# Splitting a pair's keys once, stacked over one another, with a block-diagonal shared query tile and transfers in SBUF

**Profiler page.** How to read it: one execution, slowest core, us unless ns; L and a number is a source line. 1 busy time by engine, 2 the same in 40 slices (tenths; PEclk the granted TensorE clock), 3 DMA queues, 4 the chain that set the end, 5 groups by cost and what they waited for, 6 DMA issues and landing times.

```text
span 678.6 us, 11212 instructions
## 1 busy us (share of the span) xinstructions
PE 670.3 (99%) x4192; PEld 660.4 (97%) x4192; DVE 433.6 (64%) x591; ACT 416.7 (61%) x747; POOL 460.3 (68%) x454
## 2 busy tenths in 40 slices
PE   7999999999999999999999999999999999999998
PEld 6999999999999999999999999999999999999998
DVE  5889898988989856512798056215993364137961
ACT  4888797887879876644554466345554565354541
POOL 5887977878797547675764766666666666666653
PEclk9999999999999999999999999999999999999999
DMA  7734627173461233443443454544444644434432
GB/s 160 175 83 111 143 51 192 25 170 86 108 151 43 81 96 109 129 129 115 140 125 110 140 172 129 134 125 123 126 125 121 175 124 136 128 101 147 125 100 88
DMA packets 42150, 82.34 MB, mean 121 GB/s; under 512 B 6448, under 2 KB 9072, under 8 KB 42096
## 3 DMA queue, kind: packets, MB, share of 16 engines
q1 hardware_dynamic: 39568, 78.90, 43.8%
q10 hardware_dynamic: 2528, 2.72, 1.2%
HBM read 79.20 MB, written 2.40 MB: 120 GB/s over the span
## 4 chain that ended last, share of the span: by engine, by line
PE 95%; ACT 2%; DMA 2%; DVE 1%; SPq 0%; issue 0%; PEldq 0%
PE ps L787 21%; PE ps L789 21%; PE ps L788 21%; PE ps L750 11%; PE ps L737 10%; PE ps L727 6%; PE ps L728 6%; DMA ident<-in_eye 1%; ACT big_hi L418 1%; ACT prob L422 1%; DVE big_lo L581 1%; DMA k_raw<-in_kT 0%; DVE prob L700 0%; PE ps L859 0%; ACT w_hi L412 0%; DVE prob L574 0%
## 5 line engine op out<-in xcount | busy, mean ns | idle before, releaser
L388 POOL TENSOR_TENSOR w_lo<-k_raw,w_hi 128x512 fp32r<-128x512 f32 x204 | 267.7, 1320 | 160.5 <-ACT w_hi L412 160.4
L412 ACT CAST w_hi<-k_raw 128x512 fp32r<-128x512 f32 x204 | 125.2, 619 | 135.1 <-PE ps L789 120.7
L787 PE MATMUL ps<-xt_hi,w_hi 128*128 128x384 f32 x480 | 161.4, 336 | 0.0
L788 PE MATMUL ps<-xt_lo,w_hi 128*128 128x384 f32 x480 | 160.4, 334 | 0.0
L789 PE MATMUL ps<-xt_hi,w_lo 128*128 128x384 f32 x480 | 160.4, 334 | 0.0
L574 DVE TENSOR_SCALAR_CACHE_REDUCE prob<-ps 128x1152 f32<-128x1152 f32 x72 | 97.6, 1356 | 24.8 <-PE ps L728 22.0
L787 PE MATMUL ps<-big_hi,w_hi 128*128 128x384 f32 x336 | 113.3, 337 | 0.0
L789 PE MATMUL ps<-big_hi,w_lo 128*128 128x384 f32 x336 | 113.0, 336 | 0.0
L788 PE MATMUL ps<-big_lo,w_hi 128*128 128x384 f32 x336 | 112.9, 336 | 0.0
L418 ACT CAST big_hi<-ps 128x512 fp32r<-128x512 f32 (+1 forms) x144 | 89.0, 641 | 37.9 <-PE ps L737 36.9
L581 DVE TENSOR_TENSOR big_lo<-ps,big_hi 128x512 fp32r<-128x512 f32 (+1 forms) x144 | 102.2, 750 | 2.8 <-ACT big_hi L418 1.7
(11 more groups left out here) (65 smaller groups left out, 933.7 us busy)
## 6 DMA issues: line engine op xcount, KB each, us to landing
k_raw<-in_w_stream SPq DMA_DIRECT2D x204, 256.0 KB, 2.7
k_raw<-in_kT SPq DMA_DIRECT2D x30, 288.0 KB, 4.5
q_raw<-in_qT SPq DMA_DIRECT2D x30, 288.0 KB, 5.5
v_raw<-in_v SPq DMA_DIRECT2D x16, 288.0 KB, 5.7
out_x<-prob ACTq DMA_DIRECT2D x12, 192.0 KB, 3.5
inv_wide<-inv_rows SPq DMA_DIRECT2D x8, 144.0 KB, 4.1
inv_wide<-inv_rows SPq DMA_DIRECT2D x8, 128.0 KB, 3.7
inv_rows<-row_cols SPq DMA_DIRECT2D x32, 1.1 KB
```

What stands on the lines that cost most here:

```text
L388: g.tensor_tensor(w_lo[:, s, :], w_raw[:, s, :], w_hi[:, s, :].bitcast(F32), ALU.subtract).then_inc(w_ready.sem, 1)
L412: a.copy(w_hi[:, s, :], w_raw[:, s, :]).then_inc(whi_ok.sem, 1)
L787: mm(dst, wh, hi_of(k), start=first and n == 0, stop=False)
L788: mm(dst, wh, lo_of(k), start=False, stop=False)
```

**Starting point.**

| | before |
|---|---|
| median of 3 runs | 681.44 us (680.71 to 682.34) |
| profiled execution, its own time | 680.52 us |
| span of the profile | 678.6 us |
| TensorE busy | 670.3 us, 99% |
| VectorE, ScalarE, GpSimd busy | 433.6, 416.7, 460.3 us |
| granted TensorE clock | 1.00 of full speed |
| chain that ended last | TensorE 95%, ScalarE 2%, DMA 2%, VectorE 1% |

**Computes.**

```python
def _attn_ref(q, k, v) -> np.ndarray:
    B, H, S, D = q.shape                                  # 2, 8, 1152, 64
    q_pool = q.reshape(B, H, S // 2, 2, D).mean(axis=3)
    scores = np.matmul(q_pool, k.transpose(0, 1, 3, 2)) / np.sqrt(D)
    scores = scores - np.max(scores, axis=-1, keepdims=True)
    attn = np.exp(scores)
    attn = attn / (np.sum(attn, axis=-1, keepdims=True) + 1e-09)
    return np.matmul(attn, v)
# x = softplus(attn @ w_in) @ w_out, then RMS norm, SiLU gate and a second MLP
```

**Change tried.** The two heads of a pair are loaded one over the other into the 128 partitions of one `k_raw` buffer and split at once into `kk_hi` and `kk_lo`, which lie in the space of the MLPs' weight tiles. The shared tile's queries stand as blocks on the diagonal of `qs_hi` and `qs_lo`, and its scores are made of `kk_hi` and `kk_lo` by three matmuls per block of 384. The other tiles use `kt` as before; SyncE fills it by two transfers within SBUF per head (`spread_keys`), of which head 0's follow the split and head 1's also wait for the last tile of the pair before. Keys are loaded once instead of twice. The keys of the very first head are still split by ScalarE and VectorE.

```diff
@@ -77,8 +76,11 @@
         v_raw = sb("v_raw", [P, 2, KB, D])
         kt = sb("kt", [P, 2, S], F32R)
         q_sum = sb("q_sum", [P, Q])
-        qt_hi = sb("qt_hi", [P, 2, QW], F32R)
-        qt_lo = sb("qt_lo", [P, 2, QW], F32R)
+        qt_hi = sb("qt_hi", [P, 2, FULL * P], F32R)
+        qt_lo = sb("qt_lo", [P, 2, FULL * P], F32R)
+
+        qs_hi = sb("qs_hi", [P, P], F32R)
+        qs_lo = sb("qs_lo", [P, P], F32R)
         vv = sb("vv", [P, 2, KB, 2 * D], F32R)
         prob = sb("prob", [P, NP * S])
         big_hi = sb("big_hi", [P, 2 * KB * Q], F32R)
...
@@ -102,6 +104,10 @@
         tiny = sb("tiny", [P, 1])
 
 
+        kk_hi = w_hi[:, :, :].rearrange("p s c -> p (s c)")[:, 0:S]
+        kk_lo = w_lo[:, :, :].rearrange("p s c -> p (s c)")[:, 0:S]
+
+
         w_raw = k_raw[:, :, :].rearrange("p a c -> p (a c)")[:, 0:WR * WT].rearrange("p (s c) -> p s c", s=WR)
         q_space = q_raw[:, :, :, :].rearrange("p a b c -> p (a b c)")
 
...
@@ -184,10 +190,13 @@
         gain_in = ch("gain_in")
         q_in, k_in, v_in = ([ch(f"{x}_in{par}") for par in range(2)] for x in "qkv")
         k0_in, q0_in, q1_in, first_hi, first_lo = (ch(x) for x in ("k0_in", "q0_in", "q1_in", "first_hi", "first_lo"))
-        k1_in = ch("k1_in")
-        first_in, first_split, first_apart = k_in[0].also(), first_lo.also(), first_lo.also()
+        k1_in, k2_in = ch("k1_in"), ch("k2_in")
+        k_first = [x.also() for x in (k0_in, k1_in, k2_in)]
+        first_split, first_apart = first_lo.also(), first_lo.also()
         raw_free = ch("raw_free")
         kq_ready, kq_free = ch("kq_ready"), ch("kq_free")
+        k_split, kt_in = ch("k_split"), [ch(f"kt_in{par}") for par in range(2)]
+        kt_free, kt_done, k_apart = kq_free.also(), kt_in[1].also(), k_split.also()
         q_done = kq_ready.also()
         v_ready, v_free = ch("v_ready"), ch("v_free")
         v_done = v_ready.also()
...
@@ -241,19 +250,34 @@
             def queries(g):
                 return qT[g * D:(g + 1) * D, :].rearrange("p (a q) -> p a q", a=2)
 
-            def load_keys(b, h, par):
-                sp.wait_ge(raw_free.sem, raw_free.more())
-                g = b * H + h
-                for half in (slice(0, D), slice(D, P)):
-                    sp.dma_start(k_raw[half, par, :], kT[g * D:(g + 1) * D, :]).then_inc(k_in[par].sem, 16)
-
-            def load_rest(b, h, par):
-                g = b * H + h
+            def load_keys(i):
+
+                for h in range(2):
+                    g = 2 * i + h
+                    if g > 0:
+                        sp.dma_start(k_raw[h * D:(h + 1) * D, i % 2, :], kT[g * D:(g + 1) * D, :]).then_inc(k_in[i % 2].sem, 16)
+
+            def load_rest(i, par):
+                if i > 0:
+                    sp.wait_ge(raw_free.sem, raw_free.more())
+                g = 2 * i + par
                 for half in (slice(0, D), slice(D, P)):
                     sp.dma_start(q_raw[half, par, :, :].rearrange("p a q -> p (a q)"),
                                  qT[g * D:(g + 1) * D, :]).then_inc(q_in[par].sem, 16)
                 sp.dma_start(v_raw[:, par, :, :].rearrange("p j d -> p (j d)"),
                              v[g * P:(g + 1) * P, :]).then_inc(v_in[par].sem, 16)
+
+            def spread_keys(i, par):
+
+                if par == 0:
+                    sp.wait_ge(k_split.sem, k_split.more())
+                else:
+                    if i == 0:
+                        sp.wait_ge(k_split.sem, k_split.more())
+                    sp.wait_ge(kt_free.sem, kt_free.more(2))
+                mine = slice(par * D, (par + 1) * D)
+                sp.dma_start(kt[0:D, par, :].bitcast(F32), kk_hi[mine, :].bitcast(F32)).then_inc(kt_in[par].sem, 16)
+                sp.dma_start(kt[D:P, par, :].bitcast(F32), kk_lo[mine, :].bitcast(F32)).then_inc(kt_in[par].sem, 16)
 
             def store_inverse(i):
 
...
@@ -278,21 +302,20 @@
                     sp.wait_ge(wraw_free.sem, wraw_free.more())
                 sp.dma_start(w_raw[:, s, :], w_stream[row * P:(row + 1) * P, :]).then_inc(wraw_in[s].sem, 16)
 
-            sp.sem_inc(raw_free.sem, 1)
-            for b in range(B):
-                for i in range(H // 2):
-                    if b * NF + i >= 2:
-                        store_inverse(b * NF + i - 2)
-                    if b == 0 and i == 0:
-                        load_first()
-                    else:
-                        load_keys(b, i * 2, 0)
-                    if b * NF + i >= 2:
-                        spread_inverse(b * NF + i - 2)
-                    if b > 0 or i > 0:
-                        load_rest(b, i * 2, 0)
-                    load_keys(b, i * 2 + 1, 1)
-                    load_rest(b, i * 2 + 1, 1)
+            load_first()
+            load_keys(0)
+            load_rest(0, 1)
+            for i in range(1, PAIRS):
+                spread_keys(i - 1, 1)
+                if i >= 2:
+                    store_inverse(i - 2)
+                load_keys(i)
+                if i >= 2:
+                    spread_inverse(i - 2)
+                load_rest(i, 0)
+                load_rest(i, 1)
+                spread_keys(i, 0)
+            spread_keys(PAIRS - 1, 1)
             store_inverse(PAIRS - 2)
             spread_inverse(PAIRS - 2)
             sp.wait_ge(raw_free.sem, raw_free.more())
...
@@ -310,12 +333,13 @@
             def hi(dst, src):
                 return g.tensor_scalar(dst, src, 1.0, 1.0, ALU.mult, ALU.mult)
 
-            def split_q(par, dst, src, last=True):
-                g.tensor_tensor(q_sum[:, src], q_raw[:, par, 0, src], q_raw[:, par, 1, src], ALU.add).then_inc(pool_self.sem, 1)
+            def split_q(par, hi_q, lo_q, src, rows=slice(0, P), last=True):
+                q = q_sum[rows, src]
+                g.tensor_tensor(q, q_raw[rows, par, 0, src], q_raw[rows, par, 1, src], ALU.add).then_inc(pool_self.sem, 1)
                 pool.wait_ge(pool_self.sem, pool_self.more())
-                hi(qt_hi[:, par, dst], q_sum[:, src]).then_inc(pool_self.sem, 1)
+                hi(hi_q, q).then_inc(pool_self.sem, 1)
                 pool.wait_ge(pool_self.sem, pool_self.more())
-                low = g.tensor_tensor(qt_lo[:, par, dst], q_sum[:, src], qt_hi[:, par, dst].bitcast(F32), ALU.subtract)
+                low = g.tensor_tensor(lo_q, q, hi_q.bitcast(F32), ALU.subtract)
                 if last:
                     low.then_inc(kq_ready.sem, 1)
                     pool.wait_ge(q_done.sem, q_done.more())
...
@@ -323,15 +347,27 @@
                     low.then_inc(pool_self.sem, 1)
                     pool.wait_ge(pool_self.sem, pool_self.more())
 
-            def split_k(par):
-                pool.wait_ge(kq_free.sem, kq_free.more())
-                pool.wait_ge(k_in[par].sem, k_in[par].more(2 * 16))
-                hi(kt[:, par, :], k_raw[:, par, :]).then_inc(pool_self.sem, 1)
+            def split_tiles(par, t0, t1):
+                cols = slice(t0 * P, t1 * P)
+                split_q(par, qt_hi[:, par, cols], qt_lo[:, par, cols], cols)
+
+            def split_tail(par, last):
+                rows = slice(par * D, (par + 1) * D)
+                split_q(par, qs_hi[rows, rows], qs_lo[rows, rows], slice(FULL * P, Q), rows, last)
+
+            def split_keys(i):
+
+                if i == 0:
+                    for came in k_first:
+                        pool.wait_ge(came.sem, came.more(16))
+                    pool.wait_ge(k_in[0].sem, k_in[0].more(16))
+                else:
+                    pool.wait_ge(kt_done.sem, kt_done.more(2 * 16))
+                    pool.wait_ge(k_in[i % 2].sem, k_in[i % 2].more(2 * 16))
+                hi(kk_hi, k_raw[:, i % 2, :]).then_inc(pool_self.sem, 1)
                 pool.wait_ge(pool_self.sem, pool_self.more())
-                low = slice(D, P)
-                g.tensor_tensor(kt[low, par, :], k_raw[low, par, :], kt[low, par, :].bitcast(F32), ALU.subtract).then_inc(pool_self.sem, 1)
-                pool.wait_ge(pool_self.sem, pool_self.more())
-                pool.wait_ge(q_in[par].sem, q_in[par].more(2 * 16))
+                g.tensor_tensor(kk_lo, k_raw[:, i % 2, :], kk_hi.bitcast(F32), ALU.subtract).then_inc(k_split.sem, 1)
+                pool.wait_ge(k_apart.sem, k_apart.more())
 
             def split_v(par):
                 pool.wait_ge(v_free.sem, v_free.more())
...
@@ -357,29 +393,33 @@
                 first = i == 0
                 if i >= 2:
                     x_norm(i - 2)
+                pool.wait_ge(kq_free.sem, kq_free.more())
                 if first:
-                    pool.wait_ge(kq_free.sem, kq_free.more())
-                    k_in[0].more(16)
                     pool.wait_ge(q0_in.sem, q0_in.more(2 * 16))
                 else:
-                    split_k(0)
+                    split_keys(i)
                 if i >= 2:
                     x_lo(i - 2)
+                if not first:
+                    pool.wait_ge(q_in[0].sem, q_in[0].more(2 * 16))
```

(46 more changed lines are left out.)

**Effect.** About level: a run takes 0.18% less time than it did.

| | before | after |
|---|---|---|
| median, 12 runs each | 681.21 us (680.36 to 682.71) | 679.83 us (678.16 to 682.03) |
| ratio, 95% interval | | 0.9982 (0.9974 to 0.999) |
| profiled execution, its own time | 680.52 us | 679.88 us |
| span | 678.6 us | 678.1 us |
| GpSimd busy | 460.3 us | 434.2 us |

What follows compares the result with a forecast made beforehand. TensorE was taken to bound the attention stage, a pair of heads repeating every 29.6 us. The sum was 681.4 - 4.2 = 677.2 us, with 677.3 likeliest and a range of 676.2 to 680.0.

Steps and rivals of the forecast that it cites:

- 24 x 0.176 = 4.2 us off TensorE: Shared tile's score matmuls: nine instead of twelve, three fewer per pair over eight pairs, 0.176 us each, saving 4.2 us.
- No give-back at the next wait: Behind the shared tile: VectorE's maximum and the next tile move forward by the whole 0.53 us.
- The slack is about half a microsecond, more if the queue is empty: First head's key transfers: landed at 91.8 us at worst, wanted at 92.88, or 92.35 once the tile before is shorter.
- The second head's transfers have some five tiles of room: Key transfers within SBUF for each pair's second head: some five tiles of room before they are needed.
- GpSimd drops one key split of 3.9 us per pair: GpSimd's work in the attention stage: one key split fewer per pair, 3.9 us each.
- The way to end slower: SBUF transfers 2 us longer than loads; TensorE waits about 1.5 us at seven pair starts, 10.5 in all: 687.7 us.

**Why the prediction missed.**

**Main cause.** The change was forecast to save 4.2 us and saved 1.4, or 1.8 by the ratio of a second measurement. Pairs of heads are counted from 0 here. The seven pairs from pair 1 on gave what was counted: from the first tile of pair 1 to the start of the last tile it is 203.96 us before and 200.34 after, 3.6 us less. Most of that was taken back at the beginning, by TensorE waiting for keys that were still being transferred within SBUF: the entry into pair 1 came 1.1 to 2.4 us later than before (34.74 and 36.13 in two profiles, against 33.69). The step of the prediction that failed is the slack of these transfers: it was read from the rows of pair 3, found to be half a microsecond or more, and taken to hold in all seven pairs; in pair 1 there is none. With pair 1's keys split 2.5 us earlier, ahead of a split of values, and sent ahead of that pair's second loads, pair 1 started at 32.85 without a wait and the kernel took 676.58 us, ratio 0.9938 (0.9923 to 0.9952), where the change alone has 0.9982 (0.9974 to 0.999), and 0.9973 (0.996 to 0.9986) in a second measurement. Sending them ahead of the loads without the earlier split gained nothing. A smaller part, 0.7 us behind the last tile, is left open below.

**"24 x 0.176 = 4.2 us off TensorE": right as a price, wrong in the count.** With twelve matmuls put back into the changed kernel, the shared tile took 2.09 us instead of 1.57, and the stretch from pair 1 on 203.92 us instead of 200.34. But only seven of eight pairs gave it. In pair 0 TensorE doesn't set the pace. In the second profile of the changed kernel its shared tile waited 1.0 us for GpSimd's query parts and the tile behind it 1.5 us for a transfer; in the first one the tile behind it started at 21.32, just as GpSimd's low query part was done (21.27). The kernel with twelve matmuls was 2.4 to 3.1 us slower than the changed one by the ratios and not 4.2. Its profile has the 3.6 us from seven pairs, less 0.6 behind the last tile, and beside the first profile of the changed kernel less 1.4 at the entry into pair 1, where its transfers came earlier.

**"No give-back at the next wait", behind the shared tile: right in pair 2, where it was read.** The next tile started 3.28 us behind the shared one instead of 3.82. In pair 0 half of the saving was given back: 3.63 us in the first profile instead of 3.87, for the query part just named.

**"The slack is about half a microsecond, more if the queue is empty", for the first head's key transfers: right for the stretch it was read from, and this is the step that failed in its reach.** Two issues and a landing of 4.8 us, 6.0 us from the end of the split, were set against the time until the keys of pair 3 are wanted. In pair 3 of the changed kernel it took 4.6 us, from 87.27 to 91.8, the keys were wanted at 94.30, and from pair 2 to the last tile TensorE has no wait at all. The rows came from 76 to 93 us, and were taken for all seven pairs. In pair 1 there is no such slack, and the timeline of the kernel before showed it; here its GpSimd and then its TensorE at that place:

```profile
27.68 2.68 POOL L332 TENSOR_TENSOR kt<-k_raw,kt 64x1152 fp32r<-64x1152 f32 x1
```

```profile
33.69 0.34 PE L727 MATMUL ps<-kt,qt_hi 128*128 128x384 f32 x1
```

The keys were done at 30.36 and used at 33.69. That was enough for a result that GpSimd itself writes, and 3.3 us is less than one issue of 0.53 us and a landing of 4.0 us together, and much less than the 6.0 us that the prediction allowed. In pair 1 of the changed kernel it took about 5.5 and 5.0 us from the end of the split in the two profiles. For pair 3, whose rows the prediction used, the same split ends at 85.82 and the tile starts at 92.88: 7.1 us. The difference is that GpSimd has only just worked off pair 0 when pair 1's turn comes: its second split of values there ended at 26.19, 0.26 us before it took up pair 1's keys.

**"The second head's transfers have some five tiles of room": wrong in pair 0.** These are the transfers for the four tiles behind the shared one. From pair 1 on they go out as soon as the tile buffer is free. In pair 0 they can't go before the split, which ends at about 15 to 16 us, and the tile that needs them would start near 20. Two profiles, the second of the changed kernel and that of the kernel with pair 1's head 0 transfers alone on the queue, show 1.5 and 1.6 us of wait there, for a transfer that took 5.6 or 5.7 us; in the first profile of the changed kernel it took 4.1 and the wait came later, at the entry into pair 1.

**"GpSimd drops one key split of 3.9 us per pair": in seven pairs.** Its busy time fell by 26.1 us, near seven splits and not eight, as GpSimd never split the very first head's keys. Nothing in the time hung on it.

**The way to end slower** (transfers within SBUF 2 us slower than loads, seven times): they weren't. With nothing else under way they took 3.1 us for the high parts and 4.0 for the low ones, less than the 4.8 of the key loads. The Trainium skill, "DMA: Bandwidth & Descriptors", section "Anatomy of one DMA — SWDGE (gpsimd) path", states a fixed part of some 2.0 us to which the bytes add their share, for transfers issued from GpSimd, where these are issued from SyncE; it would put 288 KB near 2.7 us, an estimate by that page of the Trainium skill. The 3.1 us measured here are 0.4 us above it. In the profiles here no transfer of this kind landed in less than 3.0 us.

**Were other transfers in flight the cause?** Only in part. With pair 1's head 0 transfers alone on the queue the landing fell from 4.9 and 4.4 us in the two profiles of the changed kernel to 4.1, and the kernel gained nothing (0.998 beside 0.9973 on the same chip). With only the second head's transfers held back until the first's had landed it was 4.7 us, and the kernel took 679.55 us, ratio 0.9971 (0.996 to 0.9983), no clear gain either. When the split ends and how long a hop takes at all decide most of it.

**Left open.** From the start of the last tile to the end, both profiles of the changed kernel have 0.7 us more than before (441.6 against 440.95). Three of the other kernels, with the same code there, haven't (440.96 to 441.02), and one has half of it (441.38). It is no single wait: TensorE has none there that would explain it, the clock was granted at 1.00, and the excess gathers in steps of 0.06 us, one about every 3 us, in two stretches of some 12 to 16 us. Its cause wasn't looked for. Which of the early transfers is late varies from run to run, as does the arrival of the first loads; no run asks for the reason.

**What to carry to other kernels.**

A slack read in the steady state says nothing of the first rounds. When a producer's result gets a new hop (here 0.5 us of issue and 4 us of landing), look at the first two rounds for the time from the producer's end to its use, and place the first productions by hand: here one reordering of GpSimd's and SyncE's work in the first round took off another 2.4 to 3.0 us by the ratios, where the change itself had taken off 1.2 to 1.8 (in the executions at full clock alone, 1.8 and 2.2). And a saving counts only in rounds where the engine that is relieved sets the pace.

**What the runs showed of the hardware.**

- Two transfers of 288 KB within SBUF, one behind the other on SyncE's queue, landed 3.1 and 4.0 to 4.1 us after their issues when alone. In pair 1, where the last load had been issued 3.5 us ahead, the second took 4.3 to 4.9 us in four profiles. With loads issued right behind them, in pair 0, it took 4.1 us in four profiles and 5.6 and 5.7 in two; what decides between them wasn't tried.
- After a wait of some 2 us in the kernel that kept the two heads' transfers apart, TensorE's granted clock stood at 0.51 for 3.5 us, the level of 1.2 GHz, and went back to 1.00; in the first profile of the changed kernel, with 2.2 us idle at the same place, it stayed at 1.00. Executions at a mean clock of 0.997 were 1.2 to 2.5 us slower than the others of the same kernel, the kernel before among them.
- Waits for these transfers were put down to the queries' low part in two profiles (done four microseconds earlier), to "issue" in two and to the transfer in two. The time of landing, worked out from the issue, was within 0.15 us of the end of the wait in all of them.
